# A transformer-like chain on one core: products of 64 rows for the low part of the MLP's up projection

### What does this kernel compute?

```python
X = np.fft.fft(x, axis=1)
X = np.fft.fft(X, axis=2)
u = x + np.real(X)
un = (u - mean(u)) / np.sqrt(var(u) + 1e-06)
ch = np.maximum(un @ w_ch1, 0.0) @ w_ch2      # w_ch1: 192 x 768, w_ch2: 768 x 192
x = u + ch                                    # and then theta = x @ w_theta, cos, sin
```

### What does the change do?

The fifth product of a block multiplied the low part of the last 64 channels' weights, twice in `w1lr`, by `ur2`'s 128 rows. Now ScalarE copies the high rows of `ur2` to both halves of a new tile `urh` (a drain, a wait and four copies per tile), and TensorE does four products for each of two blocks and then, for both blocks, one product of 64 rows each: the even block on the array's rows 0 to 63, the odd one on rows 64 to 127. So the product of the weights' low part with the low rows of `ur2`, which the fifth product contained, is not computed any more. `hp_ready`, which releases the ReLU of a block, is raised by the two half products, and no longer at the end of each block.

```diff
--- before.py
+++ after.py
@@ -236,6 +236,9 @@
         newton = alloc(C, "newton", [P, B])
 
 
+        U = ExitStack()
+        urh = alloc(U, "urh", [P, B * P], F32R)
+        U.close()
         fall = alloc(C, "fall", [P, P // 2, 2 * P])
         Q = ExitStack()
         tap_b += [alloc(Q, f"tap_b{k}", [P, 2, 3, D]) for k in range(4, 6)]
@@ -263,6 +266,7 @@
         m_in, u_ready, un_ready, rest_ready = sem("m_in"), sem("u_ready"), sem("un_ready"), sem("rest_ready")
         seed_ready, rstd_ready = sem("seed_ready"), sem("rstd_ready")
         ut_ready, uh_ready, ul_ready = sem("ut_ready"), sem("uh_ready"), sem("ul_ready")
+        urh_ready = sem("urh_ready")
         hp_ready, hh_ready, hl_ready = sem("hp_ready"), sem("hh_ready"), sem("hl_ready")
         y_ready, x2_ready, x2r_ready, x2_kept = sem("y_ready"), sem("x2_ready"), sem("x2r_ready"), sem("x2_kept")
         xt_ready, yh_ready, yl_ready = sem("xt_ready"), sem("yh_ready"), sem("yl_ready")
@@ -1539,6 +1543,12 @@
                 act.wait_ge(ut_ready, n + 1)
                 act.activation(uh1[:], bank[0][:], ACT.Copy)
                 high_rest(ur2).then_inc(uh_ready, 1)
+                act.drain()
+                wait(act, hp_ready, HB * n)
+                for low in range(2):
+                    for e in range(2):
+                        last = act.activation(rest_out(urh, e, low), f32(rest_out(ur2, e)), ACT.Copy)
+                last.then_inc(urh_ready, 1)
 
             def step_c(n, s):
                 for k in range(HB):
@@ -1822,13 +1832,28 @@
 
             pe.wait_ge(cwl_ready, 5)
 
-            def mlp_up(n, k):
+            def up_whole(n, k):
 
                 if k > 3:
                     pe.wait_ge(hl_ready, HB * n + k - 3)
                 col = slice(P * k, P * k + P)
-                accumulate(bank[up_bank[k]][:], ((w1h[:, col], uh1[:]), (w1h[:, col], ul1[:]), (w1l[:, col], uh1[:]),
-                                                (w1hr[:, col], ur2[:]), (w1lr[:, col], ur2[:]))).then_inc(hp_ready, 1)
+                for t, (l, r) in enumerate(((w1h, uh1), (w1h, ul1), (w1l, uh1), (w1hr, ur2))):
+                    pe.matmul(bank[up_bank[k]][:], l[:, col], r[:], start=(t == 0), stop=(t == 3), skip_group_check=True)
+
+            def up_halves(n, k):
+
+                if k == 0:
+                    pe.wait_ge(urh_ready, n + 1)
+                for e in range(2):
+                    part = slice(D2 * e, D2 * e + D2)
+                    pe.matmul(bank[up_bank[k + e]][:], w1lr[part, P * (k + e):P * (k + e) + P], urh[part], start=False,
+                              stop=True, skip_group_check=True, tile_position=(D2 * e, 0)).then_inc(hp_ready, 1)
+
+            def mlp_up(n, k):
+
+                up_whole(n, k)
+                if k % 2:
+                    up_halves(n, k - 1)
 
             def mlp_down(n, b):
```

### What does the profiler show before the change?

One profiled execution on the slowest core, in us unless ns is written; L12 is line 12 of the kernel. 1 busy time (PEld: TensorE's weight loads), 2 busy tenths in 40 slices (PEclk: granted clock), 3 DMA queues, 4 the chain that ended last, 5 costly groups with the idle time before them and its releaser, 6 DMA issues.

```text
span 3081.0 us, 56282 instructions
## 1 busy us (share of the span) xinstructions
PE 3016.2 (98%) x17402; PEld 2851.7 (93%) x17402; DVE 2485.8 (81%) x4461; ACT 1350.3 (44%) x2669; POOL 1625.9 (53%) x1534
## 2 busy tenths in 40 slices
PE   6898999999999999999999999999999999999999
PEld 4666589988988999999999999999999999999999
DVE  8998778888878887878788787878878787887777
ACT  2233466676675333433343343333334343334444
POOL 7997146776775554545354454545545454553221
PEclk9999999999999999999999999999999999999999
DMA  7886923333333666656666666666656665565442
GB/s 273 284 292 203 323 95 127 103 128 114 114 129 134 230 241 225 228 203 237 222 225 230 216 228 216 235 219 222 234 215 225 219 240 216 216 234 174 138 153 68
DMA packets 213165, 618.40 MB, mean 201 GB/s; under 512 B 19963, under 2 KB 61227, under 8 KB 210923
## 3 DMA queue, kind: packets, MB, share of 16 engines
q1 hardware_dynamic: 202714, 593.84, 54.8%
q10 hardware_dynamic: 10298, 22.72, 2.1%
HBM read 399.75 MB, written 216.66 MB: 200 GB/s over the span
## 4 chain that ended last, share of the span: by engine, by line
PE 72%; DVE 12%; POOLq 6%; issue 3%; ACT 3%; DVEq 2%; POOL 1%; ACTq 1%; DMA 0%; SPq 0%
PE banks L1903 64%; POOLq L1251 6%; PE banks L1714 3%; DVE hl L945 3%; DVE angle L967 2%; ACT un L1528 2%; PE banks L1817 1%; DVE angle L964 1%; PE banks L1819 1%; POOL head L1249 1%; DVEq L966 1%; DVE stats L991 1%; DVE ur L950 1%; ACT zsc L1503 1%; DVE yr L950 1%
## 5 line engine op out<-in xcount | busy, mean ns | idle before, releaser
L1903 PE MATMUL banks<-zh,wh 128*128 128x384 f32 x3828 | 1286.7, 336 | 8.6 <-DVE rbuf L1047 4.7
L1903 PE MATMUL banks<-zh,wl 128*128 128x384 f32 x3828 | 1280.2, 334 | 0.0
L1903 PE MATMUL banks<-zl,wh 128*128 128x384 f32 x3828 | 1279.5, 334 | 0.0
L1047 DVE TENSOR_TENSOR rbuf<-rbuf,banks 128x384 f32<-128x384 f32 x1161 | 642.4, 553 | 298.5 <-PE banks L1903 262.1
L1903 PEld LDWEIGHTS banks<-zh,wh 128*128 128x128 f32 x3828 | 719.5, 188 | 10.6 <-DVE wl L979 5.6
L1903 PEld LDWEIGHTS banks<-zl,wh 128*128 128x128 f32 x3828 | 719.5, 188 | 0.0
L1903 PEld LDWEIGHTS banks<-zh,wl 128*128 128x128 f32 x3828 | 719.0, 188 | 0.0
L1288 POOL TENSOR_TENSOR wsum<-wraw 128x384 f32<-128x384 f32 x176 | 178.8, 1016 | 1014.3 <-DVE wl L979 888.3
L1514 ACT ACTIVATE wh<-wsum 128x384 fp32r<-128x384 f32 x704 | 370.9, 527 | 693.1 <-PE banks L1903 687.1
L1514 ACT ACTIVATE wh<-wraw 128x384 fp32r<-128x384 f32 x528 | 278.5, 528 | 500.0 <-PE banks L1903 500.0
L979 DVE TENSOR_TENSOR wl<-wsum,wh 128x384 fp32r<-128x384 f32 x664 | 450.6, 679 | 29.9 <-ACT wh L1514 2.8
(11 more groups left out here) (160 smaller groups left out, 4474.0 us busy)
## 6 DMA issues: line engine op xcount, KB each, us to landing
wraw<-w_pairs SPq DMA_DIRECT2D x176, 768.0 KB, 6.7
rbuf<-y_scr SPq DMA_DIRECT2D x175, 768.0 KB, 5.7
y_scr<-rbuf SPq DMA_DIRECT2D x159, 768.0 KB, 4.0
xin<-x_pad SPq DMA_DIRECT2D x22, 1728.0 KB, 7.8
z_scr<-zsc SPq DMA_DIRECT2D x33, 768.0 KB, 4.0
zraw<-z_scr SPq DMA_DIRECT2D x33, 768.0 KB, 7.4
x_scr<-x1s SPq DMA_DIRECT2D x22, 576.0 KB, 3.1
mbuf<-m_scr SPq DMA_DIRECT2D x33, 384.0 KB, 3.3
```

Source lines behind the costliest of these rows:

```text
L1047: dve.tensor_tensor(part, part, dst(k, i), ALU.add).then_inc(r_done, 1)
L1903: last = pe.matmul(dst, l[w][:, q, :], r[par][:, operand, q, :], start=starts and q == 0 and t == 0, stop=q == 2 and t == 2, skip_group_ch ...
```

### How fast was the old version?

| | before |
|---|---|
| median of three runs | 3084.9 us (3081.28 to 3085.46) |
| span of the profiled execution | 3081.0 us |
| PE busy | 3016.2 us, 98% |
| DVE busy | 2485.8 us, 81% |
| ACT busy | 1350.3 us, 44% |
| POOL busy | 1625.9 us, 53% |
| chain that ended last, all lines | PE 72%, DVE 12%, POOLq 6%, ACT 3% |
| chain, L1714 (products of the up projection and of theta) | 3% |
| chain, L945 (`hl`) | 3% |

### Did it help?

Change in run time: +0.83%.

The kernel after took 3109.3 us (median; 3108.5 to 3111.3) against 3083.9 us for the one before, a ratio of 1.0083 with a 95% interval of 1.0070 to 1.0095: slower by 25 us. The forecast was 3091.5 us, with 3085 to 3101 us as the range of 8 in 10 cases.

What follows compares the result with a forecast made beforehand. The prediction took a chain mostly on VectorE to bound the 17.9 us step; removed TensorE time and added copies cost nothing, block 2's delay 0.22 us in some 30 steps, 6.6 us: 3091.5 us, 3085 to 3101 in 8 of 10 cases.

Steps and rivals of the forecast that it cites:

- TensorE's time was off the path: MLP stage: VectorE's chain, with ScalarE in between, sets the 17.9 us step; the up projection finishes before VectorE wants it.
- up to 23 us of TensorE time as removed: Up projection: at most three products of 512 columns a tile at 0.23 us each, 23 us over 33 tiles.
- the four copies on ScalarE fit into the wait ahead of the copy of theta: ScalarE: drain and four copies, about 1.5 us a tile, fit into the 2.26 us that theta's copy waited for VectorE.
- the new order delays block 2, its ReLU and VectorE's third subtraction: MLP step: third subtraction at 657.09 instead of 656.87, 0.22 us in each of some 30 steps, 6.6 us.
- the forecast of slower: Whole kernel: the change makes it slower, chance 0.5, against same 0.4 and faster 0.1.
- the term for when the half product of block 2 ends: Up projection: half product starts at 656.04, two products (0.46 us) and 0.07 us before block 3's old last product; ends 656.43.
- The case of half products that run one after the other: Up projection: if a pair's two half products run in sequence, 0.23 us more a step.

### Why was the prediction wrong?

The main cause: the change releases block 2 of the up projection only behind block 3, and that release is on the path that sets the length of a step. Counted from the first product of the step, block 2 was complete 1.46 us later than before. VectorE's low part of block 2 (`hl`, the third of its six subtractions in a step) came 0.71 us later, so 0.75 us were slack, and the step grew from 17.89 to 18.61 us; 33 such steps make about 24 of the 25 us that the kernel lost (3083.9 to 3109.3 us). With the same half products put in front of the whole ones, so that each block is released at its own end, the kernel took 3091.4 us beside 3084.9 us of before: 18 us back.

- The prediction held that TensorE's time was off the path, so that products taken away would bring nothing. That was right for the chain of before, but there was no saving to lose: it counted up to 23 us of TensorE time as removed, and TensorE was busy for 3035.9 us, before for 3016.2 us. A pair of half products, which do run side by side, costs 0.52 us of the engine beyond the product before it (0.75 - 0.23), and the two whole products that it replaces 0.46 us. Nor was there room for more: before, TensorE was busy for 35.88 of 36 us in the MLP stage, and with the half products in front, its own work set a step of 18.06 us.
- It held that the four copies on ScalarE fit into the wait ahead of the copy of theta. They take 1.7 us a tile and not 1.5 (0.42 us each), and that they fit was right for the kernel before: with the copies alone it took 3083.8 us (ratio 0.9998). In the new order it holds only nearly: whole products in the new order took 3097.8 us without copies and 3099.0 us with them, in intervals that overlap. The late release of blocks 4 and 5, of which the prediction says nothing, has a price too: with blocks 2 and 3 as before and the other pairs deferred, the kernel took 3092.7 us, 8 us more than before, and there these blocks' ReLUs and the copies stand in the chain.
- It held that the new order delays block 2, its ReLU and VectorE's third subtraction. That was the right mechanism, and the forecast of slower came from it. The size was off: 0.22 us a step, 6.6 us in all, against 0.72 us and 25 us. (It read ScalarE as free when the ReLU of block 2 began at 655.68; the rows show it at another tile's `yh` until 655.78. This does not change the sum.)
- The step that failed is the term for when the half product of block 2 ends: "two products earlier (0.46 us)" than the last product of block 3 before. This took each pair for a single whole product, 0.23 us from start to start and 0.39 us long, and so put the half product 4.67 us behind the first product of the step and VectorE's third subtraction 5.72 us behind it, against 5.50 us before. Measured were 5.05 and 6.21 us. The pair of blocks 0 and 1, which runs ahead of it, costs 0.52 us, 0.29 us more than counted; the pair of blocks 2 and 3 starts 0.32 to 0.33 us instead of 0.23 us behind its predecessor and lasts 0.49 instead of 0.39 us, 0.2 us more. Together 0.49 us: 0.22 + 0.49 = 0.71 us, the measured delay. The case of half products that run one after the other was named, with 0.23 us more a step; over 33 steps this gives 3099 us, inside the range. What came was another case: the two ran side by side, and the pairs were dear all the same, by twice as much.
- Taken apart by runs: the order alone, with whole products and no copies, costs 12.9 us; the switch to 64 rows, measured as the kernel after against the same kernel with products of 128 rows, 10 us; the copies in that order about 1 us, which is within the runs' spread.

The Trainium skill has a rule that names the gap: "TensorEngine Tiling (Array Packing)", Key Properties, says that changing the tiling mode drains TensorE, and that tiles can load weights and multiply in parallel. The trace agrees on the second: the two half products of a pair start together. It fits the first: the pair starts 0.32 us instead of 0.23 us behind the whole product, with a weight load that did not run ahead (0.36 us idle).

### What carries over to other kernels?

Deferring the last product of an accumulation to pair it with another's defers the release of the first block: before merging products, look up who reads each bank and how much slack that reader has. Two half-array products among whole ones saved no TensorE time here (0.52 us for the pair, 0.46 us for two whole products); whether many pairs one behind the other, without a change of the rows between them, would save some, no run here tried. If a block has to be merged, put the merged part first and let each block end on a product of its own: that alone took back 18 of 25 us here.

### What did the runs show of the hardware that was not expected?

A product of 64 rows by 512 columns among products of 128 rows took 0.49 us against 0.39 us. Its pair started 0.32 us behind the product before it, where a whole product starts after 0.23 us, and the instruction behind the pair did not start before 0.43 us, with 0.24 us of idle time for the weight load; so the change of the number of rows has a price on both sides. With three pairs a step the TensorE work of a step, measured where nothing else was on the chain, was 18.06 us, at a granted clock of 1.00 (2.4 GHz) as before in the same stretch, so the clock has no part in it.
